# Entry of the last stage: first-batch products interleaved with transposes, unread matmuls, a load held back

**Trace summary.** One profiled execution on the slowest core, in us unless ns is written; L12 is line 12 of the kernel. 1 busy time (PEld: TensorE's weight loads), 2 busy tenths in 40 slices (PEclk: granted clock), 3 DMA queues, 4 the chain that ended last, 5 costly groups with the idle time before them and its releaser, 6 DMA issues.

```text
span 994.8 us, 16236 instructions
## 1 busy us (share of the span) xinstructions
PE 900.2 (90%) x5991; PEld 760.0 (76%) x5991; DVE 563.0 (57%) x1203; ACT 414.4 (42%) x777; POOL 382.8 (38%) x347
## 2 busy tenths in 40 slices
PE   4798998899889986599999999999969999999996
PEld 3677787788768875488888887788858889788895
DVE  5677767776777765724657568760024525345252
ACT  4566666566656652133333333333323212132130
POOL 2454434634563232445565555555204004040000
PEclk9899999899999998799999999999979999999999
DMA  5322332232223013542665466630030020110101
GB/s 122 90 67 61 74 95 68 65 95 74 60 61 108 14 60 133 196 133 85 193 195 161 158 198 196 192 105 27 2 108 1 1 96 1 48 49 1 48 1 47
DMA packets 47643, 86.79 MB, mean 87 GB/s; under 512 B 8012, under 2 KB 16332, under 8 KB 47568
## 3 DMA queue, kind: packets, MB, share of 16 engines
q1 hardware_dynamic: 43568, 76.32, 26.8%
q0 software_dynamic: 4000, 9.45, 2.9%
HBM read 73.42 MB, written 15.99 MB: 90 GB/s over the span
## 4 chain that ended last, share of the span: by engine, by line
PE 50%; DVE 6%; DMA 4%; issue 1%; ACT 1%; POOL 0%; DVEq 0%; POOLq 0%
PE ps_h L1313 4%; PE ps_y L1332 4%; PE ps_h L1315 4%; PE ps_y L1334 4%; PE ps_h L1314 4%; PE ps_y L1333 4%; PE ps_a L1595 4%; PE ps_a L1597 4%; PE ps_a L1596 4%; PE ps_v L1595 3%; DMA w_raw<-in_w 3%; PE ps_v L1597 2%; PE ps_v L1596 2%; DVE w_low L1253 2%; PE ps_r L1595 2%; PE ps_r L1596 2%
## 5 line engine op out<-in xcount | busy, mean ns | idle before, releaser
L490 ACT COPY probs_t<-ps_ring 128x512 f32<-128x512 f32 (+1 forms) x192 | 105.9, 560 | 117.3 <-PE ps_ring L579 103.7
L780 DVE SCALAR_TENSOR_TENSOR probs<-ps_s,floor,expd 128x576 f32<-128x576 f32 x144 | 117.0, 813 | 62.9 <-ACT expd L447 62.7
L533 PE MATMUL ps_s<-k_high,q_split 128*128 128x288 f32 x336 | 108.6, 341 | 29.3 <-DVE probs L780 15.6
L1245 DVE CAST w_high<-w_raw 128x1024 fp32r<-128x1024 f32 (+1 forms) x63 | 65.0, 1048 | 98.6 <-PE ps_h L1315 50.4
L447 ACT ACTIVATE expd<-ps_s,max_tau 128x576 f32<-128x576 f32 x144 | 107.8, 749 | 12.5 <-DVE max_tau L766 12.4
L766 DVE TENSOR_REDUCE max_tau<-ps_s 128x1 f32<-128x576 f32 x144 | 106.7, 741 | 0.8 <-PE ps_s L534 0.8
L533 PEld LDWEIGHTS ps_s<-k_high,q_split 128*128 128x128 f32 x336 | 65.8, 196 | 50.5 <-DVE probs L780 29.2
L610 PE MATMUL ps_ring<-probs_t,v_pair 128*64 128x144 f32 x1280 | 92.6, 292 | 10.3 <-ACT probs_t L490 10.3
L534 PE MATMUL ps_s<-k_low,q_split 128*128 128x288 f32 x336 | 94.0, 302 | 0.0
L610 PEld LDWEIGHTS ps_ring<-probs_t,v_pair 128*64 128x64 f32 x1280 | 76.0, 137 | 21.8 <-ACT probs_t L490 13.3
L1472 POOL TENSOR_TENSOR rstd<-var_eps,exponent 128x1 f32<-128x1 f32 (+1 forms) x20 | 17.2, 860 | 180.2 <-DVE var_eps L1534 180.2
(11 more groups left out here) (235 smaller groups left out, 2046.9 us busy)
## 6 DMA issues: line engine op xcount, KB each, us to landing
w_raw<-in_w SPq DMA_DIRECT2D x64, 512.0 KB, 4.1
q_in<-in_q SPq DMA_DIRECT2D x32, 288.0 KB, 4.3
k_in<-in_k SPq DMA_DIRECT2D x32, 288.0 KB, 5.6
v_pair<-in_v SPq DMA_DIRECT2D x16, 256.0 KB, 2.7
x_rows_dram<-scratch SPq DMA_DIRECT2D x4, 1024.0 KB, 4.5
out<-scratch SPq DMA_DIRECT2D x4, 1024.0 KB, 4.3
scratch<-in_dense SPq DMA_DIRECT2D x8, 384.0 KB, 5.8
scratch<-y_rows_dram SPq DMA_DIRECT2D x3, 1024.0 KB, 5.5
```

Source lines behind the costliest of these rows:

```text
L533: nc.tensor.matmul(out, lhs, k_high[par][:, h, cols], start=first, stop=False)
L780: nc.vector.scalar_tensor_tensor(out=row_of(pair, w).rearrange("p (a c) -> p a c", a=2), in0=scores(n), scalar=floor[:, n % 4:n % 4 + 1], ...
```

**Starting point.**

| what | us |
|---|---|
| median of 3 runs | 995.79 |
| lowest and highest run | 994.01, 1001.41 |
| profiled execution, own time | 996.88 |
| profiled execution, span | 994.8 |
| TensorE busy in the span | 900.2 (90%) |
| VectorE busy in the span | 563.0 (57%) |
| mean granted TensorE clock | 0.972 |

**Computes.**

```python
def _moe2_ref(x, w_in, g_ln, w_sg, b_sg, w_out):
    h = x @ w_in                                   # 512 -> 1024
    h = gelu_tanh(h)
    u, v = h[..., :512], h[..., 512:]
    v_n = (v - mean(v)) / sqrt(var(v) + 1e-6) * g_ln
    v_s = einsum('ts,bsd->btd', w_sg, v_n) + b_sg[None, :, None]
    return x + (u * v_s) @ w_out
```

**Patch.** 24 matmuls of 512 columns from a tile of ones, whose result nobody reads, are put ahead of batch 0's transposes. Of batch 0 only tiles 0 and 1 are turned first; then the v products of tile t are followed by the transposes of tile t + 2. The product of a tile of batch 0 waits for the split of its own tile only. Batch 0's transposes go to `ps_r` and `ps_v`, so none shares a bank with the products in `ps_a`. ScalarE copies tiles 2 to 4 between its activations. The small constants' loads and batch 1's load are issued only when batch 0's last tile has landed. The tile of ones moves to an allocation that lives through the program.

```diff
--- before.py
+++ after.py
@@ -37,6 +37,7 @@
 IN_COLS = DC * 2 * G
 TURN, BUFS = 6, 3
 SKIP = NT
+ENTRY_FILLS = 24
 AT_SG = IN_COLS + DC * D
 DENSE = DC * 2 * G + DC * D + QT * S
 
@@ -218,7 +219,7 @@
     run = sb("run", [P, E], F32R)
     less_region = sb("less_region", [P, E], F32R)
     before = sb("before", [P, P], F32R)
-    ones = sb("ones", [P, P], F32R)
+    ones = route["ones"]
     place8 = sb("place8", [P, QT, E])
     place = sb("place", [P, QT])
     place_up = sb("place_up", [P, QT])
@@ -1383,7 +1384,7 @@
     rstd = sb("rstd", [P, QT])
     exponent = sb("exponent", [P, 1])
     prob_b = sb("prob_b", [P, QT])
-    ident, prob = route["ident"], route["prob"]
+    ones, ident, prob = route["ones"], route["ident"], route["prob"]
     w_in = [dense[part][:, 0:IN_COLS].rearrange("p (c f) -> p c f", c=DC) for part in ("high", "low")]
     w_out = [dense[part][:, IN_COLS:IN_COLS + DC * D].rearrange("p (c d) -> p c d", c=DC) for part in ("high", "low")]
     w_sg = [t[:, 0:QT * S].rearrange("p (t s) -> p t s", t=QT) for t in w1]
@@ -1406,6 +1407,7 @@
         sem("mixed"), sem("biased"), sem("gated"), sem("gated_high_done"), sem("gated_split"))
     row_done, row_out, stored = sem("row_done"), sem("row_out"), sem("stored")
     passed = sem("passed_g")
+    FIRST_BANKS = [ps_r[:, 0, :], ps_r[:, 1, :], ps_v[:, 0, :], ps_v[:, 1, :], ps_r[:, 0, :]]
     A_ITEMS = QT + 2 * DC
     V_ITEMS = 2 * DC
 
@@ -1414,8 +1416,10 @@
         for b in range(B):
             body(b, b % 2, b // 2, b == B - 1)
 
-    def y_bank(t):
-
+    def y_bank(b, t):
+
+        if b == 0:
+            return FIRST_BANKS[t]
         return ps_a[:, t % 2, :] if t % 4 < 2 else ps_v[:, t % 2, :]
 
     def batch_rows(dram, b, at, n):
@@ -1443,6 +1447,7 @@
         for t in range(QT):
             r = rows(t)
             sp.dma_start(y[0][0:r, t, :], io["y_rows"][P * t:P * t + r, :]).then_inc(first_loaded[t], 16)
+        sp.wait_ge(first_loaded[QT - 1], 16)
         sp.dma_start(g_ln[:], io["g_ln"]).then_inc(bias_loaded, 16)
         sp.dma_start(b_sg, io["b_sg"].to_broadcast([P, S])).then_inc(bias_loaded, 16)
         load(1, 1)
@@ -1475,14 +1480,14 @@
 
     @block.scalar
     def _(act):
-        def y_high(b):
-            for t in range(QT):
+        def y_high(b, tiles=range(QT)):
+            for t in tiles:
                 r = rows(t)
                 act.wait_ge(y_done, QT * b + t + 1)
-                nc.scalar.copy(y_t[0][:, :, P * t:P * t + r], y_bank(t)[:, 0:DC * r].rearrange("p (c q) -> p c q", q=r)).then_inc(y_high_done, 1)
+                nc.scalar.copy(y_t[0][:, :, P * t:P * t + r], y_bank(b, t)[:, 0:DC * r].rearrange("p (c q) -> p c q", q=r)).then_inc(y_high_done, 1)
 
         nc.scalar.activation(warm[:], prob[0:1, 0:1], ACT.Gelu_apprx_tanh)
-        y_high(0)
+        y_high(0, range(2))
 
         def body(b, par, k, last):
             for n in range(A_ITEMS):
@@ -1491,6 +1496,8 @@
                 if n < QT:
                     r = rows(n)
                     nc.scalar.activation(v[0:r, n, :], bank[0:r, 0:G], ACT.Gelu_apprx_tanh).then_inc(a_out, 1)
+                    if b == 0 and n + 2 < QT:
+                        y_high(0, range(n + 2, n + 3))
                 else:
                     c, half = divmod(n - QT, 2)
                     nc.scalar.activation(u_t[:, c, HALF * half:HALF * half + HALF], bank[:, 0:HALF], ACT.Gelu_apprx_tanh).then_inc(a_out, 1)
@@ -1517,7 +1524,7 @@
 
                 r = rows(t)
                 dve.wait_ge(y_high_done, QT * b + t + 1)
-                nc.vector.tensor_tensor(y_t[1][:, :, P * t:P * t + r], y_bank(t)[:, 0:DC * r].rearrange("p (c q) -> p c q", q=r),
+                nc.vector.tensor_tensor(y_t[1][:, :, P * t:P * t + r], y_bank(b, t)[:, 0:DC * r].rearrange("p (c q) -> p c q", q=r),
                                         y_t[0][:, :, P * t:P * t + r].bitcast(F32), ALU.subtract).then_inc(y_split, 1)
 
         def body(b, par, k, last):
@@ -1596,38 +1603,48 @@
             nc.tensor.matmul(out, lhs(0), rhs(1), start=False, stop=False)
             return nc.tensor.matmul(out, lhs(1), rhs(0), start=False, stop=last)
 
+        def turn_tile(b, par, t):
+
+            r = rows(t)
+            pe.wait_ge(y_scaled, QT * b + t + 1)
+            pe.sem_inc(passed, 1)
+            for c in range(DC):
+                last = nc.tensor.transpose(y_bank(b, t)[:, c * r:c * r + r], y[par][0:r, t, P * c:P * c + P], ident[0:r, 0:r])
+            last.then_inc(y_done, 1)
+
         def turn_y(b, par):
             for t in range(QT):
-                r = rows(t)
 
                 if t < 2:
-                    if b > 0:
-                        pe.wait_ge(a_out, A_ITEMS * b)
+                    pe.wait_ge(a_out, A_ITEMS * b)
                 elif t < 4:
-                    if b > 0:
-                        pe.wait_ge(biased, V_ITEMS * b)
+                    pe.wait_ge(biased, V_ITEMS * b)
                 else:
                     pe.wait_ge(y_split, QT * b + t - 3)
-                pe.wait_ge(y_scaled, QT * b + t + 1)
-                pe.sem_inc(passed, 1)
-                for c in range(DC):
-                    last = nc.tensor.transpose(y_bank(t)[:, c * r:c * r + r], y[par][0:r, t, P * c:P * c + P], ident[0:r, 0:r])
-                last.then_inc(y_done, 1)
-
-        turn_y(0, 0)
+                turn_tile(b, par, t)
+
+        for _ in range(ENTRY_FILLS):
+            nc.tensor.matmul(ps_a[:, 0, :].rearrange("p (a c) -> p a c", a=4), ones[:], ones[:].unsqueeze(1).to_broadcast([P, 4, P]),
+                             start=True, stop=True)
+        for t in range(2):
+            turn_tile(0, 0, t)
 
         def body(b, par, k, last_batch):
             at = A_ITEMS * b
             for t in range(QT):
                 r = rows(t)
 
-                pe.wait_ge(y_split, QT * b + (2 if t == 0 else QT))
+                pe.wait_ge(y_split, QT * b + (t + 1 if b == 0 else 2 if t == 0 else QT))
                 if t >= 2:
                     pe.wait_ge(a_out, at + t - 1)
                 for c in range(DC):
                     last = product(ps_a[0:r, (t + 1) % 2, 0:G], lambda p: y_t[p][:, c, P * t:P * t + r],
                                    lambda p: w_in[p][:, c, G:2 * G], c == 0, c == DC - 1)
                 last.then_inc(a_done, 1)
+                if b == 0 and t + 2 < QT:
+                    if t + 2 == QT - 1:
+                        pe.wait_ge(y_split, 1)
+                    turn_tile(0, par, t + 2)
             for c in range(DC):
                 for half in range(2):
                     n = QT + 2 * c + half
@@ -1677,6 +1694,7 @@
             return whole.enter_context(nc.sbuf_tensor(name, shape, dt))
 
         route = {
+            "ones": sb("ones", [P, P], F32R),
             "ident": sb("ident", [P, P]), "prob": sb("prob", [P, B * QT]),
             "slot_col": sb("slot_col_i", [1, SLOTS + 2], I32), "ids_of": sb("ids_of", [P, COLS + SLOTS], I32), "slot_expert": sb("slot_expert_i", [1, SLOTS], I32),
             "slots_end": sb("slots_end_i", [1, E], I32),
```

**Outcome.** About level: a run takes 0.36% less time than it did.

The changed kernel takes 993.44 us (median of 20 runs, 989.24 to 998.21), the kernel before 997.02 us (median of 20, 993.43 to 1001.41). The ratio is 0.9964 with a 95% interval of 0.9950 to 0.9978: faster by 2.2 to 5.0 us, 3.6 in the median. The profiled executions span 987.3 us after and 994.8 us before, a difference of 7.5 us that must be read with care: of it 4.2 us lie ahead of the last stage, where nothing was changed.

The account below looks back on a forecast made before the run. The last stage's entry was taken as bound by a chain; v products end at 732.8 + 13.8 + 1.2 = 747.8 instead of 753.2, 5.4 us sooner, carried to the end. Forecast 990.4 us, range 987.5 to 994.5.

Parts of the forecast that it names:

- The chain: Entry of the last stage: TensorE idles 6.9 us for scatter, read-back and scaling; these stay, first transposes at 730.9 as before.
- The fills fit into the idle time: Behind the experts' products: 24 unread products cost 5.5 us at full clock, 724.1 to 729.6, inside the idle 6.9 us.
- The first product: Batch 0's first product starts at about 732.8 instead of 737.39, no longer behind the turning of tiles 2 to 4.
- The products with turnings between them: Batch 0's v products: 60 matmuls take 13.8 us, three turnings between them about 1.2 us, ending at 747.8 instead of 753.2.
- They should keep the clock up: Entry: the unread products hold full clock, since a stretch with 1.2 us of idle time kept 1.00.
- this case: Entry: clock still falls during the sparse transposes; some ten products at half speed, about 2 us of the gain go.
- The gain reaches the end: Behind the entry TensorE is 90% busy or more in every slice, so the 5.4 us carry through.
- Holding the loads: Loads of constants and batch 1: holding costs nothing, as neither is read before VectorE has split the last tile.
- The other side: Entry: half-clock fills, 10.9 us, push transposes back 4 us, waits eat the rest; 996 to 997 us; no separate chance.

**Why the prediction was right, and where it was too generous.**

The prediction said 990.4 us, 5.4 us faster, inside 987.5 to 994.5. The measured 993.44 lies in the range, the direction is right, and the size is not: 3.6 us, with an interval of 2.2 to 5.0 that leaves out 5.4.

**The main cause of the gain is the entry of the last stage, which went from 29.15 to 24.30 us in the profiles.** The entry is the stretch from the start of ScalarE's last copy of the experts' output to the first u product; the "rest" below runs from there to the end; "fills" are the unread products. The gain has two parts of about the same size. Turning only two of batch 0's five tiles ahead of its first product, and the others between the products, gave 2.4 us by itself (29.15 to 26.78 us with neither unread products nor held loads). The unread products gave another 2.3 us on top (26.57 without them, 24.30 with them), because the granted clock, at half speed in the kernel before over the turnings and the first ten products, stayed at full speed.

**The chain.** The prediction read TensorE's 6.9 us of idle time behind the experts' products as the wait for scatter, read-back and scaling, which the change leaves as it is. Right: the transposes started 6.83 us after the last copy before and 6.94 after.

**The fills fit into the idle time.** Predicted 5.5 us for 24 of them, measured 5.63, with 1.52 us to spare. With 44 in place of 24 the transposes started 2.9 us later and the entry grew to 27.13 us, so they are free only inside the gap.

**The first product.** Predicted 8.7 us after the last copy, measured 8.97.

**The products with turnings between them.** Predicted 13.8 + 1.2 = 15.0 us, measured 15.33. The starts of successive tiles' products are 3.2, 3.2 and 3.3 us apart where a turning stands between, and 2.7 us where none does in the kernel before; each turning costs about 0.5 us with the restart of the products, not 0.4. These two terms make the entry 24.30 instead of 23.7 us: 4.85 us won, not 5.4.

**"They should keep the clock up."** This held mostly, not always. In the first two profiles of the changed kernel no product was slow; in the third, with the same fills and the same gaps to within 0.15 us, eight were, and the entry was 25.80 us. Of seven profiles with 24 fills and the new order (those three and four with further edits) it is the only slow one. The prediction named this case and its price nearly rightly (about ten products, some 2 us; measured eight, 1.5 us). That a clock kept up at the start of the turning can still fall was plainest with the fills alone put into the kernel before, in its one profile: 1.00 over the first eight transposes, 0.59 over the sparse turning of the rest, 0.50 behind it, and a gain of 0.9 us. Filling those gaps as well brought the entry from 28.26 to 26.54 us. So the new order does more than start the products early: it puts dense work where the sparse turning stood. The Trainium skill says of the slow products at a kernel's start, in "TensorE: Matmul & The Clock Gate", section "What's actually happening", that their number is "run-variable" for one and the same kernel. No run here shows a kernel's start; behind a gap inside the kernel the traces vary too, with none, none and eight in three profiles of the changed kernel.

**"The gain reaches the end."** This is where most of the missing time went, as far as the profiles show. TensorE is indeed the bound behind the entry: from the first u product to the last mixing product the profiles have 219.44 and 219.45 us. But the prediction read the page as showing TensorE busy for 90% or more in every slice behind the entry, and the last slice shows 6 tenths:

```profile
PE   4798998899889986599999999999969999999996
```

This slice holds a wait of 2.3 us ahead of the last batch's output products, beside the tail of the program. In all three profiles of the changed kernel the clock was at half speed for 3.4 us at the start of these products and the rest took 243.1 to 243.2 us; in both of the kernel before it stayed up and the rest took 241.6. The prediction's ground for a clock that stays up was a stretch with 1.2 us of idle time. That carries to waits of 1.2 us, of which the eleven profiles that left these waits as they were have 33, none with a lower clock; over the wait of 2.3 us eight of the same eleven lost it. With nine fills in this wait, and four in each of the 1.2 us ones, the rest was 241.59 us, and the clock stayed up as well in the two kernels in which the wait was shortened to 1.0 us or filled after that. So it is the wait of 2.3 us that costs the 1.56 us.

Why the changed kernel pays it and the kernel before doesn't is not shown. All seven profiles with the new order and the full wait lost the clock there. With the old order three kept it, the two of the kernel before and the one with 24 fills, and the one with the gaps between the turnings filled too lost it. So neither the fills nor the order decides alone. The place of the wait may: where the entry had a stretch at half clock, the wait came 230.7 to 231.1 us after the clock's last rise in the three profiles that kept it and 232.2 to 232.7 us after it in the three that lost it. No run moved it on purpose. If the changed kernel always pays, 4.85 - 1.56 = 3.3 us are left, close to the 3.6 of the medians. A slow entry of 1.5 us in one profile of seven would take another 0.2 us, by an estimate that rests on a single case. The rest of the 5.4 us that were forecast is the 0.6 us of the two terms above.

**Holding the loads.** The prediction said that it costs nothing to hold the loads of the constants and of batch 1 back; it also brings nothing that the profiles show. With those loads issued at once the entry was 24.21 us, and VectorE waited 11.7 us in all for batch 0's tiles against 11.6 with the hold.

**The other side.** Fills at half clock that push the turning back by 4 us did not occur: in every profile with fills the first 24 took 5.6 us.

**A look past the change.** The waits behind the entry, three of 1.2 us and one of 2.3, held as much as the entry gave. Putting the first output tile ahead of the next batch's last turning, on the seven of eight pieces that it reads, shortened the rest from 243.13 to 236.57 us (241.57 in the kernel before), and the kernel took 986.94 us, 0.9889 of the kernel before (0.9845 to 0.9933). With that, the first product split into its high and its low half and four fills in the last wait the kernel took 984.91 us, 0.9856 of the kernel before (0.9822 to 0.9891).

**What to carry to other kernels.**

When a gap ahead of a dense stretch can't be closed, fill it with unread products up to the gap's length and no more, but look at what follows: here the same 24 fills were worth 0.9 us ahead of a sparse stretch (one profile) and 2.3 us ahead of a dense one, where one profile of seven still had 1.5 us of slow products. Look for the waits behind the change as well: a wait of 2.3 us took back 1.56 of the 4.85 us. Look for work that can go ahead of a wait before filling the wait; one tile moved in front of a 1.2 us wait, three times, and a shorter last wait gave 5.0 us against the kernel before, as much as the whole change of the entry. And compare a stage by lengths inside it, when stages that nobody touched move by 10 us from one execution to the next.

**What the runs showed of the hardware.**

- The granted clock can differ between executions of one program whose gaps agree to within 0.15 us: 1.00 at the first products in two profiles, 0.5 in the third, with starts 0.43 us apart instead of 0.23.
- Half a clock costs less than it seems where other engines set the pace: with the clock kept up by fills in the old order, the first product started at 12.77 us instead of 13.31, since the transposes of the later tiles wait for VectorE's scalings (1.0 us ahead of tile 2 at half clock, 0.5 us behind the fills at full clock); most of what came back were the 2.1 us of the first ten products.
- A wait of 2.3 us ahead of the last products was followed by half speed for 3.4 us in eight of the eleven profiles that left that wait as it was, and never in the three that filled or shortened it. The waits of 1.2 us in the same eleven profiles, 33 in all, left the clock at 1.00.
- The first transposes start 6.8 to 6.9 us after the last copy of the stage before in every profile with up to 24 fills; the way of the rows through DRAM lies in this stretch, and no run here touched it.
